# A delta-rule kernel on one core: odd heads' state rows hold the two batches exchanged, their outputs in two PSUM banks each

### Which function is being tuned?

```python
for t in range(S):                                   # S = 768, state: [B, H, 48, 48]
    kt, vt, bt = k_n[:, :, t], v[:, :, t], beta[:, :, t, None]
    y[:, :, t] = np.einsum('bhd,bhde->bhe', q[:, :, t], state)
    v_old = np.einsum('bhde,bhd->bhe', state, kt)
    state = state + bt[:, :, :, None] * np.einsum('bhd,bhe->bhde', kt, vt - v_old)
# routed:  out[skip > 0] = xc + gate * (relu(xc @ w1[e]) @ w2[e]),  e = argmax(xc @ w_gate)
# dense:   h = relu(x @ w_in);  return (h * h) @ w_out
```

### What does the change do?

In the host's layout the rows of the odd heads' keys and queries (head size on the partitions) have the two batches exchanged, so the state of batch b of an odd head lies at partitions 64(1-b), and the products with it read the rows of one batch's half and write the columns of the other's. Outputs of even heads lie in one PSUM bank and those of odd heads in a second: the Gram products in gA and gB, keys on state and y together in the two banks `ky`, the state change with logits and ranks in `mz`, whose second bank is the former `zb`. Head halves are now even and odd heads. Both Gram groups are one (`gram_all`), after `level_tu(0)`; `keys_on_state` moves ahead of `level_x(2)`; VectorE's residual `Rs` moves ahead of the second Gram copy; `from_state` waits for that residual, since both outputs share banks.

```diff
--- before.py
+++ after.py
@@ -141,8 +141,10 @@
         one_hot, counts_h = sb("one_hot", [P, B, E], F16), sb("counts_h", [P, E], F16)
         added = sb("added", [P, E])
         place_i, token = sb("place_i", [P, B], I32), sb("token", [P, B], I32)
-        bX, bU, gA, gB, zb, yb, kb, mb = (ctx.enter_context(nc.psum_tensor(n, [P, 512], F32)) for n in (
-            "bX", "bU", "gA", "gB", "zb", "yb", "kb", "mb"))
+        bX, bU, gA, gB = (ctx.enter_context(nc.psum_tensor(n, [P, 512], F32)) for n in ("bX", "bU", "gA", "gB"))
+        ky, mz = (ctx.enter_context(nc.psum_tensor(n, [P, 2, 512], F32)) for n in ("ky", "mz"))
+        mb, zb = mz[:, 0], mz[:, 1]
+        K_AT, Y_AT = 0, G * D
 
         in_kq = [sem(f"in_kq{b}") for b in range(KQB)]
         in_kv, in_w = ([sem(f"in_{x}{b}") for b in range(2)] for x in ("kv", "w"))
@@ -159,6 +161,7 @@
             "z0_full", "z0_copied", "bz_full", "rmz_ready", "er_ready", "dz_full", "z_ready"))
         v_scaled, kg_ready, ks_full, r_ready = (sem(x) for x in ("v_scaled", "kg_ready", "ks_full", "r_ready"))
         r_high, r_low, e_high, e_low = (sem(x) for x in ("r_high", "r_low", "e_high", "e_low"))
+        y_begun = sem("y_begun")
         y_full, xs_ready, s_full, s_ready, xt_full, xts_ready, lg_full, lg_drained = (sem(x) for x in (
             "y_full", "xs_ready", "s_full", "s_ready", "xt_full", "xts_ready", "lg_full", "lg_drained"))
         x_stored = [sem("x_stored0"), sem("x_stored1")]
@@ -167,7 +170,7 @@
             "routed", "one_hot_ready", "rank_full", "rank_used", "place_steps", "place_ready", "counted"))
         gated, exp_done, gate_ready, gate_stored = sem("gated"), sem("exp_done"), sem("gate_ready"), sem("gate_stored")
         ids_placed, first_ids_in, cleared = sem("ids_placed"), sem("first_ids_in"), sem("cleared")
-        halves = (slice(0, G), slice(G, H))
+        halves = (slice(0, H, 2), slice(1, H, 2))
 
         def of_blocks(ap, lev, odd):
 
@@ -181,9 +184,22 @@
 
             return slice(CH * b, CH * (b + 1))
 
-        def of_state(b):
-
-            return slice(CH * b, CH * b + D)
+        def of_state(h, b):
+
+            at = CH * (b ^ h % 2)
+            return slice(at, at + D)
+
+        def of_parity(ps, at, h):
+
+            return ps[:, h % 2, at + D * (h // 2):at + D * (h // 2 + 1)]
+
+        def by_parity(ps, at):
+
+            return ps[:, :, at:at + G * D].rearrange("p a (k d) -> p k a d", d=D)
+
+        def paired(ap):
+
+            return ap.rearrange("p (k a) d -> p k a d", a=2)
 
         def in_quadrants(ap):
 
@@ -430,7 +446,7 @@
                 def transposed(half, ps):
                     if gram:
                         act.wait_ge(tr_full[half], i + 2)
-                        copy(act, T[:, n, halves[half]].rearrange("p h t -> p (h t)"), ps, tin_ready[half])
+                        copy(act, T[:, n, halves[half]], ps.rearrange("p (h t) -> p h t", h=G), tin_ready[half])
 
                 if i % 4 == 2 and i < PAIRS - 2:
                     root(i // 4 + 2)
@@ -464,7 +480,7 @@
                     act.wait_ge(y_full, i)
                     if i >= 3:
                         act.wait_ge(x_stored[n], 32 * ((i - 1) // 2))
-                    copy(act, xs[:, n], yb[:, 0:DM], xs_ready)
+                    copy(act, xs[:, n].rearrange("p (k a d) -> p k a d", a=2, d=D), by_parity(ky, Y_AT), xs_ready)
                 from_x(3)
                 from_u(3)
                 transposed(0, gA[:])
@@ -473,7 +489,7 @@
                 transposed(1, gB[:])
                 if post:
                     act.wait_ge(xt_full, i)
-                    copy(act, xTs[:, n].rearrange("p a t -> p (a t)"), yb[:, 0:DM], xts_ready)
+                    copy(act, xTs[:, n].rearrange("p a t -> p (a t)"), ky[:, 0, 0:DM], xts_ready)
                 from_u(LAST)
                 if i == -1:
                     squares(4, 0, 2)
@@ -667,7 +683,7 @@
                     if i >= 2:
                         dve.wait_ge(y_full, i - 1)
                     for k in range(G):
-                        h = G * half + k
+                        h = 2 * k + half
                         at = H * ((i + 1) % 4) + h
                         last = dve.scalar_tensor_tensor(
                             out=BA[:, (i + 1) % BAB, h], in0=(gA, gB)[half][:, P * k:P * (k + 1)],
@@ -703,6 +719,13 @@
                 if post:
                     dve.wait_ge(e_high, i)
                     dve.tensor_tensor(Ep[:, 1], Er[:], Ep[:, 0], ALU.subtract).then_inc(e_low, 1)
+                if inverse:
+                    dve.wait_ge(ks_full, i + 1)
+                    dve.wait_ge(v_scaled, i + 1)
+                    if post:
+                        dve.wait_ge(rmz_ready, i)
+                    dve.tensor_tensor(paired(Rs[:]), paired(R[:, par, :, D:2 * D]), by_parity(ky, K_AT),
+                                      ALU.subtract).then_inc(r_ready, 1)
                 gram_drain(1)
                 if i == PAIRS:
                     mark_best(BATCHES - 1)
@@ -713,12 +736,6 @@
                     place_ids(BATCHES - 1)
                     count(BATCHES - 1)
                     gates_last(0)
-                if inverse:
-                    dve.wait_ge(ks_full, i + 1)
-                    dve.wait_ge(v_scaled, i + 1)
-                    if post:
-                        dve.wait_ge(rmz_ready, i)
-                    dve.tensor_tensor(Rs[:], R[:, par, :, D:2 * D], by_heads(kb), ALU.subtract).then_inc(r_ready, 1)
                 level(3)
                 if inverse:
                     dve.wait_ge(r_high, i + 1)
@@ -726,8 +743,8 @@
                 level(LAST)
                 if post and i <= PAIRS - 2:
                     dve.wait_ge(s_full, i)
-                    state = St[0:PH, (i - 1) % 2]
-                    dve.tensor_tensor(state, state, by_heads(mb)[0:PH], ALU.add).then_inc(s_ready, 1)
+                    state = paired(St[0:PH, (i - 1) % 2])
+                    dve.tensor_tensor(state, state, by_parity(mz, 0)[0:PH], ALU.add).then_inc(s_ready, 1)
                 if i == 0:
                     squared_sums(5)
                 elif 1 <= i <= PAIRS - 7:
@@ -772,7 +789,7 @@
             def turns_beside(n):
 
                 for _ in range(n):
-                    pe.matmul(zb[:], ones_h[:], bc(ones_h[:], 4), start=True, stop=True)
+                    pe.matmul(zb, ones_h[:], bc(ones_h[:], 4), start=True, stop=True)
 
             pe.wait_ge(ones_set, 1)
             turns(9)
@@ -837,16 +854,16 @@
 
                     return ps[quadrant(b), D * h:D * (h + 1)]
 
-                def gram_of(half):
+                def gram_all():
                     if not gram:
                         return
-                    if half == 0:
-                        pe.wait_ge(in_kq[(i + 1) % KQB], 16 * ((i + 1) // KQB + 1))
-                    for h, b in pairs(range(H)[halves[half]]):
-                        of = kq[of_state(b), (i + 1) % KQB, h]
-                        last = pe.matmul((gA, gB)[half][quadrant(b), P * (h % G):P * (h % G + 1)], of[:, 0:CH], of,
+                    pe.wait_ge(in_kq[(i + 1) % KQB], 16 * ((i + 1) // KQB + 1))
+                    for h, b in pairs():
+                        of = kq[of_state(h, b), (i + 1) % KQB, h]
+                        last = pe.matmul((gA, gB)[h % 2][quadrant(b), P * (h // 2):P * (h // 2 + 1)], of[:, 0:CH], of,
                                          start=True, stop=True)
-                    last.then_inc(g_full[half], 1)
+                        if h >= H - 2 and b == 1:
+                            last.then_inc(g_full[h % 2], 1)
 
                 def transposes(half):
                     if not gram:
@@ -884,17 +901,20 @@
 
                 def from_state():
 
-                    if i >= 2:
-                        pe.wait_ge(xts_ready, i - 1)
+                    if inverse:
+                        pe.wait_ge(r_ready, i + 1)
                     for h, b in pairs():
-                        pe.matmul(of_head(yb, h, b), kq[of_state(b), (i - 1) % KQB, h, CH:P], St[of_state(b), (i - 1) % 2, h],
-                                  start=h == 0, stop=False, skip_group_check=True)
+                        at = of_state(h, b)
+                        last = pe.matmul(of_parity(ky, Y_AT, h)[quadrant(b)], kq[at, (i - 1) % KQB, h, CH:P],
+                                         St[at, (i - 1) % 2, h], start=h < 2, stop=False, skip_group_check=True)
+                    last.then_inc(y_begun, 1)
 
                 def from_chunk():
 
                     pe.wait_ge(z_ready, i)
+                    pe.wait_ge(y_begun, i)
                     for h, b in pairs():
-                        last = pe.matmul(of_head(yb, h, b), BA[quadrant(b), (i - 1) % BAB, h, CH:P], Z[quadrant(b), h],
+                        last = pe.matmul(of_parity(ky, Y_AT, h)[quadrant(b)], BA[quadrant(b), (i - 1) % BAB, h, CH:P], Z[quadrant(b), h],
```

(14 more changed lines are left out.)

### What did one profiled run look like?

How to read it: one execution, slowest core, us unless ns; L and a number is a source line. 1 busy time by engine, 2 the same in 40 slices (tenths; PEclk the granted TensorE clock), 3 DMA queues, 4 the chain that set the end, 5 groups by cost and what they waited for, 6 DMA issues and landing times.

```text
span 970.9 us, 27629 instructions
## 1 busy us (share of the span) xinstructions
PE 938.7 (97%) x11707; PEld 844.1 (87%) x11708; DVE 496.0 (51%) x994; ACT 445.6 (46%) x803; POOL 315.8 (33%) x305
## 2 busy tenths in 40 slices
PE   7999999999999998899999899999999999999998
PEld 4788888888888884899999789899899898898897
DVE  5476777767676663364554643333333333343332
ACT  5466666666666662345555333333333333332322
POOL 5445666666666653356556300000000000000000
PEclk9699999999999999799999999999999999999999
DMA  7243343535323311246565600010100200100100
GB/s 209 63 128 105 106 125 104 179 116 158 115 85 116 96 43 19 84 169 232 201 214 209 215 24 1 9 58 1 56 11 0 65 0 0 65 0 0 65 1 32
DMA packets 39224, 84.47 MB, mean 87 GB/s; under 512 B 9656, under 2 KB 29786, under 8 KB 36816
## 3 DMA queue, kind: packets, MB, share of 16 engines
q1 hardware_dynamic: 36176, 77.89, 25.6%
q0 software_dynamic: 2944, 5.05, 1.4%
HBM read 67.16 MB, written 17.42 MB: 87 GB/s over the span
## 4 chain that ended last, share of the span: by engine, by line
PE 89%; DVE 5%; issue 2%; DMA 2%; POOL 1%; ACT 1%; DVEq 0%; POOLq 0%
PE acc L1526 21%; PE h L1510 21%; PE h L1424 7%; PE acc L1438 6%; PE bX L807 4%; PE bX L824 3%; PE bU L828 3%; PE kb L918 3%; PE mb L881 3%; PE gB L847 3%; PE gA L847 3%; PE yb L897 2%; PE yb L890 2%; DVE X L658 2%; PE mb L905 2%
## 5 line engine op out<-in xcount | busy, mean ns | idle before, releaser
L1387 DVE SCALAR_TENSOR_TENSOR sqr<-h,relu 128x512 f32<-128x512 f32 x96 | 66.4, 692 | 183.8 <-ACT relu L1274 183.8
L1274 ACT ACTIVATE relu<-h 128x512 f32<-128x512 f32 x96 | 57.6, 600 | 191.7 <-PE h L1510 191.5
L658 DVE TENSOR_TENSOR X<-bX,cst 128x512 f16<-128x512 f32 x120 | 82.7, 689 | 96.0 <-PE bX L807 90.4
L1526 PE MATMUL acc<-w_hi,hl 128*128 128x384 f32 x384 | 129.7, 338 | 0.0
L1526 PE MATMUL acc<-w_hi,hh 128*128 128x384 f32 x384 | 129.5, 337 | 0.0
L1526 PE MATMUL acc<-w_lo,hh 128*128 128x384 f32 x384 | 129.0, 336 | 0.0
L1510 PE MATMUL h<-xh,w_hi 128*128 128x512 f32 x288 | 115.1, 400 | 0.0
L1510 PE MATMUL h<-xh,w_lo 128*128 128x512 f32 x288 | 114.0, 396 | 0.0
L1510 PE MATMUL h<-xl,w_hi 128*128 128x512 f32 x288 | 113.8, 395 | 0.0
L1390 DVE TENSOR_TENSOR hl<-sqr,hh 128x512 fp32r<-128x512 f32 x96 | 66.5, 692 | 67.0 <-ACT hh L1276 67.0
L381 ACT ACTIVATE T<-bX 128x512 f16<-128x512 f32 x96 | 57.1, 595 | 82.2 <-PE bX L824 81.9
(11 more groups left out here) (165 smaller groups left out, 1991.1 us busy)
## 6 DMA issues: line engine op xcount, KB each, us to landing
raw<-wts SPq DMA_DIRECT2D x18, 1536.0 KB, 7.0
kq<-kqT SPq DMA_DIRECT2D x24, 448.0 KB, 4.1
R<-kv SPq DMA_DIRECT2D x24, 384.0 KB, 4.1
x_rows<-xs SPq DMA_DIRECT2D x48, 192.0 KB, 4.1
rows_in<-x_rows SPq DMA_DIRECT2D x8, 768.0 KB, 4.5
kn<-k_rows SPq DMA_DIRECT2D x24, 192.0 KB, 2.5
out<-rows_out SPq DMA_DIRECT2D x24, 192.0 KB, 1.9
raw_w<-first_w SPq DMA_DIRECT2D x24, 128.0 KB, 3.5
```

Of the source, the lines that this page charges most:

```text
L658: dve.tensor_tensor(of_blocks(X[:, lev], lev, 0), in_blocks(bX, lev), mask.unsqueeze(1).broadcast_to([P, H, *mask.shape[1:]]), ALU.mult).t ...
L1387: dve.scalar_tensor_tensor(out=sqr[:, f % 2], in0=hb[f % 2][:], scalar=0.0, in1=relu[:, f % 2], op0=ALU.max, op1=ALU.mult).then_inc(m_sqr, 1)
L1526: last = pe.matmul(acc[sub][:, 0:DM], h[:, f % 4, sub * P:(sub + 1) * P], w[1][:, f // 8].rearrange("p (f d) -> p f d", f=8)[:, f % 8], st ...
```

### What were the times without the change?

| | |
|---|---|
| median of 3 runs | 969.22 us (966.3 to 978.14) |
| span of the profiled execution | 970.9 us |
| PE (TensorE matmul) busy | 938.7 us, 97% |
| PEld (TensorE weight load) busy | 844.1 us, 87% |
| DVE (VectorE) busy | 496.0 us, 51% |
| ACT (ScalarE) busy | 445.6 us, 46% |
| POOL (GpSimd) busy | 315.8 us, 33% |
| chain that ended last | PE 89%, DVE 5% |
| stretch from 165 to 300 us | PE 131.25 us busy of 135, granted clock 1.00 |

### Did it help?

The edit cost 0.72% of the run time.

The changed kernel took 977.53 us (median of 11 runs, 969.74 to 980.99), the kernel before 966.30 us (median of 11, 963.27 to 978.14); the ratio is 1.0072, 95% interval 1.004 to 1.0103. In a later job the same pair gave 972.07 us (10 runs, 963.03 to 985.01) and 966.87 us, ratio 1.0009 (0.9968 to 1.005). So the change costs between nothing and 1%, and gains nothing. Ratios leave out runs more than 1.5% above the fastest of their kernel (two of the ten of the change in the later job, six of ten with the third TT buffer alone, one or two in three other kernels); medians and ranges here are of all runs.

What follows compares the result with a forecast made beforehand. TensorE was taken to bound the 24 chunk steps of about 14.4 us. The terms, 24 x (1.5 - 0.8 + 0.1 - 0.1), were put at 17 to 19 us off 969, giving 950 us, range 927 to 977.

Steps and rivals of the forecast that it cites:

- Four tiles for the odd heads' products: Gram, keys on state, queries on state and state change use four tiles, not two: 1.5 us saved a step.
- floor of 27 ns for one matmul: On TensorE, one matmul takes at least about 27 ns, so the state change hardly gains from four tiles.
- for one fewer tile-group change: On TensorE, one change of tile group fewer in each step saves 0.1 us.
- The gap at level 2: Keys on state moves ahead, so TensorE stands about 0.8 us a step during VectorE's masked copy of the level-2 product.
- Queries on state wait for the residual: TensorE's queries on state wait 0.1 us or so a step for VectorE's Ep and residual.
- The sum: Over 24 chunk steps, 1.5 - 0.8 + 0.1 - 0.1 us each: 17 to 19 us off 969.
- The rival: Four tiles bring nothing, matmuls being issue-limited; the level-2 stall adds 19 us, 988 us; chance of over 2% slower 0.13.

### Why was the prediction wrong?

**Outcome.** A gain of 19 us was forecast (950 us, range to 977). Measured were 977.5 against 966.3 us in one job and 972.1 against 966.9 in another: same or up to 1% slower. The main cause is TensorE's clock. With less work and more waits, TensorE was busy 246 us of a 280 us stretch of the loop, where it had been 273, and its granted clock there fell from 1.00 to 0.90, that is 55 us at the lower level of 1.2 GHz. Each of these cost 0.29 to 0.35 us (0.29 from ten runs of the changed kernel, 963.4 us at a mean clock of 0.985 to 985.0 at 0.947; 0.35 from four loop steps that took 55.9 us at full clock and 64.6 us at 0.81), so 16 to 19 us were lost. At full clock the loop would have been 24 x (14.40 - 13.94) = 11 us shorter (us a step before and after, the latter the mean of 13.98 and 13.89 in two profiles). That leaves 5 to 8 us more. In the two profiles the first expert product, behind the loop, started 7.3 us later (402.5 against 395.2 us), and the span was 4.9 us longer (975.8 against 970.9).

The clock as cause was tested with products that nobody reads, put into the new waits, which shortens no wait. With 9 and 7 of them in a step the clock in the loop was 0.99 and the median 965.6 us, beside 0.89 and 972.1 us without them; with 13, 9 and 5 the clock was 0.98 and the time 970.0 us, 0.9997 (0.9969 to 1.0026) of the kernel before. The clock answers clearly. The times agree with it, though the two ratios of the first pair, 0.9996 and 1.0009, overlap within their intervals. Whether it is the smaller load or the waits that lower the clock isn't separated, as these products change both.

**Four tiles for the odd heads' products: too small.** The prediction read a floor of 27 ns for one matmul out of the old rows and took 1.5 us a step (its parts, 0.85 and 0.5, make 1.35). The rate rose 1.7 to 1.8 times. With everything else of the change kept and only the tiles put back to two, the Gram products took 1.89 us and the three state groups 1.06, 1.06 and 0.85; with four tiles 1.03, 0.62, 0.61 and 0.51. That is 2.1 us, and 16 ns a matmul in the state change, well under the floor. What looked like an issue limit was the two tiles' own time. The Trainium skill, page "TensorEngine Tiling (Array Packing)", section "Theoretical Speedup", gives up to 2x for a dimension of 64 or less. By these groups, 1.7 to 1.8 times from two tiles to four, the trace agrees. The prediction's 0.1 us "for one fewer tile-group change" has no row behind it; what the runs show is that the two Gram groups in one, still on two tiles, took 1.89 us where they had taken 2 x 1.02.

**The gap at level 2: right in size, wrong in kind.** Keys on state moved away, and TensorE stood 0.79 us, as forecast (0.8). With the new order but two tiles, a step took 0.86 us longer than before, so there it was a term of the sum. With four tiles it runs beside a longer chain on VectorE: with keys on state put back into that gap the wait fell to 0.2 us, another of 0.5 us opened ahead of it, and the step stayed at 13.98 us.

**Queries on state wait for the residual, 0.1 us: no such wait.** What the prediction missed stood next to it. The second solve waits 0.50 us for Ep, its input, whose subtraction on VectorE took 1.23 us. The old rows had 0.82 us, and neither is its own time: in all traces of this case it ends about 0.42 us after the GpSimd operation (Br) beside it, and it takes 0.55 us where Br isn't running. At 0.55 us it would have been done at 169.65, before TensorE was ready for the solve at 169.88; by this estimate the whole wait comes from GpSimd. GpSimd's own chain, which starts with that solve, ends late and holds the gB transposes 0.36 us, and ScalarE's copy after them holds the next step 0.21 us. With shorter TensorE groups, engines that had been covered became the end of the step. The Trainium skill, page "TensorEngine Tiling (Array Packing)", section "PSUM Bottleneck", says that tiling speeds up TensorE but not the evacuation of PSUM. Here such copies are part of what was left (four Gram copies, 1.12 us, and the level-2 copy, 0.69 us, both in the chain that holds the solve); the rest of it, Ep on VectorE and Br and TT on GpSimd, reads no PSUM.

**The sum: its size at full clock was in part luck.** The terms make 24 x 0.7 = 17 us (19 with the last line's 950 us); the full-clock steps gave 11. Two errors cancelled: four tiles and the joined Gram groups took 2.2 us off a step, not 1.6, and the new waits put 1.9 back, not 0.9. Even so 11 us less would have been a gain, inside the range. The prediction failed at the step from the sum to the time: it took 24 times a step's net off 969 us at the granted clock of the old rows, 1.00, so that a change of the clock was a term put at nothing without a reason, though the change takes TensorE's work away and puts waits in its place. In its place the runs showed a clock of 0.90 in the loop and 16 to 19 us lost by it. The rival that it named, four tiles that bring nothing and 988 us, was wrong in cause, as the four tiles bring 2.1 us a step. The kernel with two tiles in the new order took 989.2 us, so its price for the new stall alone was about right.

### What carries over to other kernels?

Where TensorE is busy nearly all the time at full clock, a change that shortens its work and opens waits has a second price: ask whether the clock will hold, price both, and read the granted clock of the loop before any chain. Add up what each other engine does between two TensorE products, since halving the products makes the next engine's chain the step; find that chain before moving a group that covered it. Count in it what runs beside what: here a VectorE subtraction of two SBUF tensors went on until a GpSimd operation beside it had ended. A wait can be closed (a third buffer) and what is left be filled with unread products that end before it does: together they turned a change that gained nothing into one that is 0.5% faster than the kernel before.

### What did the runs show of the hardware?

- In float32, 64x64 tiles that share the rows they read or the columns they write still run beside each other, here with their outputs in different PSUM banks: 32 products of 48 columns took 0.61 us on four tiles and 1.06 on two on the diagonal, 1.7 times the rate.
- The clock fell without any long stop of TensorE. The waits in a step of the change were 0.79, 0.50, 0.36 and 0.21 us, and in the 10 us at 0.61 above it was recorded busy for 9.88 us. (Three idle spans of 1.5 to 1.7 us in that loop lie in groups of which 7 to 23 products have no record, so they may be no stops; the falls near 72 and 87 us have none of them near.) The chunk output's 32 products took 1.14 us at full clock and 1.95 us in a stretch at the lower level:

```profile
171.84 1.14 PE L917 MATMUL ky<-Z,BA 64*64 64x48 f32 x32
...
234.40 1.95 PE L917 MATMUL ky<-Z,BA 64*64 64x48 f32 x32
```

- The time of one kernel follows its mean clock from run to run: the ten runs of the change in the later job go from 963.0 us at 0.983 to 985.0 us at 0.947, the ten with 9 and 7 unread products in a step only from 962.5 us at 0.995 to 969.4 us at 0.989. The spread itself isn't fixed: in the first job eleven runs of the change lay within 11 us.
- A VectorE subtraction with bf16 output of 128x384 (both inputs in SBUF) goes on until a GpSimd operation on SBUF data beside it has ended. In the changed kernel GpSimd's Br lasts from 168.65 to 169.91 and the subtraction ends at 170.33; in the kernel before, Br ends at 158.51 and the subtraction at 158.93, again 0.42 us later; without Br beside it it takes 0.55 us. In all 13 traces the 18 to 22 subtractions of Ep that are recorded beside Br end 0.40 to 0.44 us after it, whether the two overlap by 0.4, 0.8 or 1.0 us. VectorE's level-2 copy, which reads PSUM, takes 0.68 or 0.69 us beside Br and without it. No run moved Br alone, so this is read from rows and not tested by an edit.

```profile
157.25 1.26 POOL L352 TENSOR_TENSOR Br<-BA,cst 128x512 f16<-128x512 f32 x1 [0.31 <-DVE BA L672]
...
248.61 0.55 DVE L721 TENSOR_TENSOR Ep<-Er,Ep 128x384 bf16<-128x384 f32 x1
```
